# Fused attention, soft mixture and MLP on one core: another order of the first attention steps, and unused products at the MLP's head

## The chip, the cores and the metric

The kernel runs on one core of a Trainium2 chip. The metric is the device time of one execution in microseconds. Three timed executions of the kernel before gave 385.59 us as their median (385.49 to 385.93). One further execution was recorded by the hardware profiler; all rows below come from it.

## What is computed

The reference chains three parts in float32: sliding-window attention over 4 batches of 8 heads and 576 tokens, a soft mixture of 8 experts with 32 slots, and an MLP with a leaky activation.

```python
# attention: window 128, head bias slopes[h] * -|i - j|
scores = np.where(mask, q @ k.T / 8 + bias, -1e9)
attn = softmax(scores)                      # + 1e-9 in the denominator
x = (attn @ v)                              # laid out as (2304 tokens, 512)
# soft mixture
logits = x @ phi                            # (2304, 32)
slot_input = softmax_over_tokens(logits).T @ x
slot_out[e] = relu(slot_input[e] @ w1[e]) @ w2[e]     # 8 experts, 4 slots each
x = softmax_over_slots(logits) @ slot_out
# MLP
h = x @ w_in                                # (2304, 2048)
out = np.maximum(0.01 * h, h) @ w_out       # (2304, 512)
```

## The kernel before, in words

All engines run instruction streams written out by hand, joined by semaphores; nothing is planned by a tool. The order of statements in each engine's function is the order on that engine.

**Attention** is a pipeline of NSU = 40 steps. A step `s` holds two query tiles of 128 rows, each for a pair of heads (two heads per pair, 16 pairs over all batches). Its work passes through four engines. TensorE multiplies q by k into a score bank (`scores(s)`, L535); VectorE subtracts the bias, masks and takes the row minimum (`mask`, L1191); ScalarE takes the exponentials (`exps`, L945); TensorE transposes the probabilities two steps later (`turn_probs(s)`, LAG_T = 2, L559); ScalarE copies them out of PSUM (`copy_probT`, L953); TensorE weighs the values three steps later (`weigh_values(s)`, LAG_PV = 3, L581 and L592). VectorE then divides and saves x (`save`, four steps later), and TensorE transposes x for the logits five steps later (`turn_x`, L609). Each product of float32 operands stands in the trace as two instructions.

`turn_probs(s)` waits for the exponentials of step s and for the copies of step s-1, since both use the same two PSUM banks. `scores(s)` for s of 2 and more waits until step s-2 has been masked. SyncE issues all loads of q, k and v in the order of their use; the load of the first q and k is cut, so that the first step can begin on a part of them. The bias tables are built on VectorE: that of head pair 0 before the loop (`build_bias(0)`, L1170), the others at the step in which the pair first comes, so that pair 1's is built in front of the masks of step 2.

**Unused products at the start.** TensorE's stream begins with `keep_busy(6)` (L673), six products of a zeroed 128x128 tile into `logit_bank`, whose result nothing reads, and after the scores of steps 0, 1 and 2 come two, two and one more (L676 to L677). They are line L670 in the trace.

**Experts.** After the last step come the logits, the slots' inputs, `experts_up` (L749), `turn_hidden` (L763) and `experts_down` (L774); they work on 32 slot rows in four column groups. ScalarE and VectorE meanwhile build the stack of combination weights `c_stack` (float32 split into two parts; `c_lo_done` counts the last of its parts).

**The MLP's head.** ScalarE copies the experts' sums into `so_part` (L1057), TensorE joins the parts and transposes them (L793), `project(0)` multiplies them by the first quarter of w_in (L807), ScalarE and VectorE split the result into `g_stack` (L1066, L1371), and `first_block` starts the dense part: `up` (L823) forms h for 384 tokens at a time, ScalarE and VectorE apply the leaky activation and split it into g_hi and g_lo, and three products per 128 tokens (L847, later L836 to L838) add it into the output banks.

Of the kernel before, what the change touches and what calls it, by code (L numbers as in the profile page):

```python
# [9 lines left out]
def build(nc, q, k, v, phi, w1, w2, w_in, w_out, out):  # L10
# [33 lines left out]
    with ctx:  # L44
# [113 lines left out]
        p_copied = sem("p_copied")  # L158
        p_copied_late = sem("p_copied_late")
# [169 lines left out]
        def p_copies(s, i):  # L329

            return 2 * s + i + 1 if s < NSU - 3 else 2 * (NSU - 3) + s - (NSU - 3)
# [188 lines left out]
        def _(pe):  # L520
# [19 lines left out]
            def wait_copied(s, i):  # L540
                late = late_copies(s, i)
                if late is None:
                    pe.wait_ge(p_copied, p_copies(s, i))
                else:
                    pe.wait_ge(p_copied_late, late)
# [50 lines left out]
            def turn_x(s):  # L596
                pe.wait_ge(x_saved, s + 1)
                if s < X_LATE:
                    pe.wait_ge(p_copied, min(2 * (s + LAG_X - LAG_T), NG_T))
                    if s >= 1:  # L600
                        pe.wait_ge(xT_copied, s)
                else:
                    pe.wait_ge(masked, units_before(NG_T - 2))
                    pe.wait_ge(xT_copied, s - 1)
# [62 lines left out]
            def keep_busy(n):  # L667

                for i in range(n):
                    nc.tensor.matmul(logit_bank[:, 0:P], x_odd[:, 0, 0:P], x_odd[:, 0, P:2 * P], start=True, stop=True)  # L670

            pe.wait_ge(zeros_ready, 1)
            keep_busy(6)  # L673
            for s in range(NSU):
                scores(s)
                if s < 3:  # L676
                    keep_busy([2, 2, 1][s])  # L677
# [110 lines left out]

            pe.wait_ge(d_sums_inverted, 1)
# [59 lines left out]
            def first_block():  # L849

                pe.wait_ge(c_lo_done, C_PARTS)
# [85 lines left out]
        def _(act):  # L937
# [53 lines left out]
            for s in range(NSU - 1):  # L991
                if s >= LAG_T:
                    copy_probT(s - LAG_T, 0)
                if s >= LAG_X:
                    copy_xT(s - LAG_X)
                if s >= LAG_T:
                    copy_probT(s - LAG_T, 1)
# [144 lines left out]
        def _(dve):  # L1142
# [76 lines left out]

            dve.wait_ge(prob_zeroed, 1)  # L1220
# [48 lines left out]
            def copy_probT(s, i):  # L1269
                dve.wait_ge(p_turned, step(s)[i][0] + 1)  # L1270
                dve.wait_ge(weighed, s - 1)
                src, dst = p_turned_of(s, i)
                nc.vector.tensor_copy(dst, src).then_inc(p_copied_late, 1)

            for s in range(NSU):
                if s >= LAG_PV + 1:
                    save(s - LAG_PV - 1)
                for i, (g, n, t) in enumerate(step(s)):
                    if 0 < n < HP and g % QT == 0:
                        build_bias(n)  # L1280
                for i in range(2):
                    mask(s, i, 0)
                    mask(s, i, 1)
                if of_batch(s, 1) is not None:
# [216 lines left out]
```

## Time and profile before

| | before |
|---|---|
| median of three timed executions | 385.59 us (385.49 to 385.93) |
| the profiled execution, device time | 384.78 us |
| its span, first to last instruction | 383.0 us |
| TensorE matmuls busy | 376.3 us, 98% of the span, 3509 instructions |
| TensorE weight loads busy | 289.1 us, 75% |
| VectorE busy | 220.8 us, 58% |
| ScalarE busy | 198.6 us, 52% |
| GpSimd busy | 11.9 us, 3% |
| chain that ended last | 97% TensorE |

The device time exceeds the span by 1.78 us in the same execution. Matmuls are pipelined, so a busy time adds up the stretches in which at least one is in flight; it doesn't mean the array at its peak. Lines such as L535 are those of the kernel before.

### The profile page before, as it was taken

Reading aid. Unit: us, or ns where it says so; the run is one execution under the profiler, and the core shown is the slowest. Engines: PE = TensorE matmul, PEld = TensorE weight load, DVE = VectorE, ACT = ScalarE, POOL = GpSimd, SP = SyncE. Lnnn points to the kernel's source line nnn. Section 1 sums busy time; section 2 is a strip of 40 time slices with the busy share of each in tenths; the row PEclk is TensorE's granted clock in tenths of the full one; section 3 lists DMA queues with packets and bytes.
Section 4 is the critical chain, followed back from the end, with each engine's and each line's share of the span. In section 5 each row is a group of like instructions: output and inputs, shape, how many; then the busy total and the mean of one; then the engine's idle time right before and its main releaser. Section 6 shows DMA issues by size and latency. Waiting matters only on the chain.

```text
span 383.0 us, 9329 instructions
## 1 busy us (share of the span) xinstructions
PE 376.3 (98%) x3509; PEld 289.1 (75%) x3509; DVE 220.8 (58%) x738; ACT 198.6 (52%) x531; POOL 11.9 (3%) x46
## 2 busy tenths in 40 slices
PE   8999999999999999799999999999999999999996
PEld 7788878868886333477788888888888888888885
DVE  6766766665675582398756444644554464446443
ACT  4888778768772151586644334433443344334431
POOL 1200000000000100111100000000000000000000
DMA  7698788778999999950002000200020001002002
GB/s 252 250 346 302 256 312 289 248 297 274 407 428 418 429 426 411 414 217 0 3 0 82 2 2 0 84 0 0 2 82 1 3 26 56 2 0 82 3 1 82
DMA packets 16109, 62.09 MB, mean 162 GB/s; under 512 B 2112, under 2 KB 2880, under 8 KB 12096
## 3 DMA queue, kind: packets, MB, share of 16 engines
q1 hardware_dynamic: 15776, 61.20, 42.0%
q8 instruction: 28, 0.46, 0.5%
q10 hardware_dynamic: 288, 0.30, 0.2%
q14 instruction: 17, 0.14, 0.1%
HBM read 56.77 MB, written 4.72 MB: 161 GB/s over the span
## 4 chain that ended last, share of the span: by engine, by line
PE 97%; DVE 1%; ACT 1%; issue 1%; DVEq 0%; ACTq 0%
PE bank L836 11%; PE bank L838 10%; PE bank L837 10%; PE bank L535 6%; PE turned L559 6%; PE bank L592 6%; PE turned L837 6%; PE turned L838 5%; PE turned L836 5%; PE bank L581 5%; PE bank L823 4%; PE turned L774 4%; PE bank L749 4%; PE turned L609 3%; PE bank L847 2%; PE bank L670 1%
## 5 line engine op out<-in xcount | busy, mean ns | idle before, releaser
L1435 DVE SCALAR_TENSOR_TENSOR g_sb<-bank,h_sb 128x384 f32<-128x384 f32 x93 | 51.8, 557 | 93.4 <-ACT h_sb L1112 93.2
L1112 ACT COPY h_sb<-bank 128x384 f32<-128x384 f32 x93 | 44.5, 478 | 117.6 <-PE bank L823 117.4
L836 PE MATMUL bank<-w_hi,g_hi 128*128 128x512 f32 x178 | 70.0, 394 | 0.1
L838 PE MATMUL bank<-w_hi,g_lo 128*128 128x512 f32 x178 | 70.1, 394 | 0.0
L837 PE MATMUL bank<-w_lo,g_hi 128*128 128x512 f32 x178 | 69.9, 393 | 0.0
L945 ACT ACTIVATE prob<-prob,row_min 128x192 f32<-128x192 f32 (+1 forms) x144 | 52.0, 440 | 4.3 <-DVE row_min L1191 4.3
L1442 DVE TENSOR_TENSOR g_lo<-g_sb,g_hi 128x384 fp32r<-128x384 f32 x93 | 51.0, 549 | 0.1
L1117 ACT CAST g_hi<-g_sb 128x384 fp32r<-128x384 f32 x93 | 48.0, 516 | 0.5 <-DVE g_sb L1435 0.5
L953 ACT COPY probT<-turned 128x384 f32<-128x384 f32 (+1 forms) x76 | 33.3, 443 | 19.5 <-PE turned L559 18.4
L836 PEld LDWEIGHTS bank<-w_hi,g_hi 128*128 128x128 f32 x178 | 33.4, 188 | 9.2 <-DVE g_lo L1442 1.9
L838 PEld LDWEIGHTS bank<-w_hi,g_lo 128*128 128x128 f32 x178 | 33.4, 188 | 7.0
L837 PEld LDWEIGHTS bank<-w_lo,g_hi 128*128 128x128 f32 x178 | 33.4, 187 | 3.9
L837 PE MATMUL turned<-w_lo,g_hi 128*128 128x512 f32 x92 | 36.0, 392 | 0.0
L838 PE MATMUL turned<-w_hi,g_lo 128*128 128x512 f32 x92 | 36.0, 391 | 0.0
L836 PE MATMUL turned<-w_hi,g_hi 128*128 128x512 f32 x92 | 35.8, 389 | 0.0
L535 PE MATMUL bank<-qk 64*64 64x192 f32 (+2 forms) x576 | 34.7, 319 | 0.0
L823 PE MATMUL bank<-c_stack,g_stack 128*128 128x384 f32 x96 | 32.5, 339 | 1.3 <-DVE g_stack L1371 1.3
L1191 DVE CUSTOM_DVE_ANT_0 prob<-bank,bias_first 128x192 f32<-128x192 f32 (+2 forms) x108 | 29.9, 329 | 2.7 <-PE bank L535 2.5
L592 PE MATMUL bank<-v,probT 64*64 64x65 f32 x512 | 27.2, 225 | 0.0
L559 PE MATMUL turned<-ident,prob 128*128 128x128 f32 x192 | 26.8, 276 | 0.0
L592 PEld LDWEIGHTS bank<-v,probT 64*64 64x64 f32 x512 | 21.6, 133 | 3.5 <-issue 1.3
L1199 DVE TENSOR_SCALAR den_eps<-bank 128x4 f32<-128x4 f32 (+1 forms) x40 | 6.4, 160 | 30.0 <-PE bank L592 29.9
(175 smaller groups left out, 463.4 us busy)
## 6 DMA issues: line engine op xcount, KB each, us to landing
slot<-in_moe_w_dram SPq DMA_DIRECT2D x22, 1024.0 KB, 8.1
slot<-in_moe_w_dram SPq DMA_DIRECT2D x5, 2048.0 KB, 13.1
v<-in_v_dram SPq DMA_DIRECT2D x16, 325.0 KB, 4.3
qk<-in_q_dram SPq DMA_DIRECT2D x15, 288.0 KB, 4.1
qk<-in_k_dram SPq DMA_DIRECT2D x15, 288.0 KB, 4.9
slot<-in_moe_w_in_dram SPq DMA_DIRECT2D x4, 1024.0 KB, 15.0
out_dram<-o_sb SPq DMA_DIRECT2D x5, 768.0 KB, 3.6
slot<-in_moe_w_out_dram SPq DMA_DIRECT2D x7, 512.0 KB, 18.2
```

What stands on the lines that cost most here:

```text
L535: last = nc.tensor.matmul(score_bank[2 * (s % 2) + u][part, i * KEYS + a:i * KEYS + z], qk[n % NB][head, 0, q0:q0 + HALF], qk[n % NB][head ...
L559: last = nc.tensor.transpose(probT_bank[i][:, c * P:(c + 1) * P], src[:, c * P:(c + 1) * P], ident[:, :])
L592: last = nc.tensor.matmul(o_view[part, i, h, :], probT[keys, s % 2, i, at:at + HALF], v_one[n % NB][keys, kt, h, :], start=t == QT - 1 and ...
L823: nc.tensor.matmul(bank[6 + f % 2][:, 0:GW], g_stack[:, f * P:(f + 1) * P], c_stack[:, bass.ds(grp * GW, GW)], start=True, stop=True).then ...
L836: nc.tensor.matmul(acc, hi, w_hi[:, f, :], start=(f == 0), stop=False)
L837: nc.tensor.matmul(acc, hi, w_lo[:, f, :], start=False, stop=False)
L838: last = nc.tensor.matmul(acc, lo, w_hi[:, f, :], start=False, stop=(f == FT - 1))
L945: last = nc.scalar.activation(view, view, ACT.Exp, bias=row_min[:, s % 3, 2 * i + u:2 * i + u + 1], scale=-1.0)
L1112: nc.scalar.copy(h_sb[:, f % 2, :], bank[6 + f % 2][:, 0:GW]).then_inc(h_copied, 1)
L1117: nc.scalar.copy(g_hi[:, lf % NR2, :], g_sb[:, lf % 2, :]).then_inc(ghi_done, 1)
L1435: nc.vector.scalar_tensor_tensor(out=g_sb[:, f % 2, :], in0=bank[6 + f % 2][:, 0:GW], scalar=0.01, in1=h_sb[:, f % 2, :], op0=ALU.mult, op ...
L1442: nc.vector.tensor_tensor(g_lo[:, lf % NR2, :], g_sb[:, lf % 2, :], g_hi[:, lf % NR2, :].bitcast(f32), ALU.subtract).then_inc(glo_done, 1)
```

## The change

The steps at the start: the five unused products after the scores of steps 0, 1 and 2 are gone, the six ahead of step 0 stay. Pair 1's bias table is built ahead of the loop. The copies of step 0's transposed probabilities go from ScalarE's step 2, where they stood ahead of that step's exponentials, to VectorE's step 2, behind its masks; they count on a semaphore of their own, and the other counts are lowered by two.

At the MLP's head: seven unused products of 128 by 512 elements from `c_stack` into `bank[2]`, two ahead of the joins (L793) and five behind `project(0)`, ahead of the first `up`. The wait for `c_lo_done` moves from the first block to ahead of the first two.

```diff
         def p_copies(s, i):
-            return 2 * s + i + 1 if s < NSU - 3 else 2 * (NSU - 3) + s - (NSU - 3)
+            return 2 * s + i - 1 if s < NSU - 3 else 2 * (NSU - 3) + s - (NSU - 3) - 2
...
             def wait_copied(s, i):
                 late = late_copies(s, i)
-                if late is None:
+                if s == 0:
+                    pe.wait_ge(p_copied_first, i + 1)
+                elif late is None:
...
-                    pe.wait_ge(p_copied, min(2 * (s + LAG_X - LAG_T), NG_T))
+                    pe.wait_ge(p_copied, p_copies(s + LAG_X - LAG_T - 1, 1))
...
             pe.wait_ge(zeros_ready, 1)
-            keep_busy(6)
+            keep_busy_first(6)
             for s in range(NSU):
                 scores(s)
-                if s < 3:
-                    keep_busy([2, 2, 1][s])
...
             experts_down(3)
 
+            def keep_busy(n):
+                for i in range(n):
+                    nc.tensor.matmul(bank[2][:, :], c_stack[:, TAIL:TAIL + P], c_stack[:, TAIL:S], start=True, stop=True)
+
+            pe.wait_ge(c_lo_done, C_PARTS)
+            keep_busy(2)
             pe.wait_ge(d_sums_inverted, 1)
...
             def first_block():
-                pe.wait_ge(c_lo_done, C_PARTS)
+                keep_busy(5)
                 up(0, 0, 0)
...
             for s in range(NSU - 1):
-                if s >= LAG_T:
+                if s > LAG_T:
                     copy_probT(s - LAG_T, 0)
                 if s >= LAG_X:
                     copy_xT(s - LAG_X)
-                if s >= LAG_T:
+                if s > LAG_T:
                     copy_probT(s - LAG_T, 1)
...
+            build_bias(1)
             dve.wait_ge(prob_zeroed, 1)
...
             def copy_probT(s, i):
                 dve.wait_ge(p_turned, step(s)[i][0] + 1)
-                dve.wait_ge(weighed, s - 1)
+                if s >= 2:
+                    dve.wait_ge(weighed, s - 1)
                 src, dst = p_turned_of(s, i)
-                nc.vector.tensor_copy(dst, src).then_inc(p_copied_late, 1)
+                nc.vector.tensor_copy(dst, src).then_inc(p_copied_late if s else p_copied_first, 1)
...
-                    if 0 < n < HP and g % QT == 0:
+                    if 1 < n < HP and g % QT == 0:
                         build_bias(n)
                 for i in range(2):
                     mask(s, i, 0)
                     mask(s, i, 1)
+                if s == LAG_T:
+                    copy_probT(0, 0)
+                    copy_probT(0, 1)
```

## Rows read from the trace of the kernel before

**Rows 1.** The page: the chain that ended last, shares of the span by engine.

```profile
PE 97%; DVE 1%; ACT 1%; issue 1%; DVEq 0%; ACTq 0%
```

**Rows 2.** Stretches: length, busy PE, PEld, DVE, ACT, POOL (instructions), clock, DMA, GB/s.

```profile
0.00:5.00 5.00, 3.81 (x26) 3.57 (x28) 3.07 (x25) 1.28 (x1) 1.40 (x8) 1.00 0.55 136
...
155.30:160.80 5.50, 3.53 (x74) 2.86 (x74) 1.61 (x7) 3.69 (x15) 0.28 (x1) 1.00 1.03 417
...
172.00:378.00 206.00, 205.92 (x942) 169.85 (x941) 109.79 (x210) 86.20 (x192) 2.31 (x8) 1.00 0.05 20
```

**Rows 3.** Timeline, TensorE, 4 to 12 us: start, length, instruction, count [idle before].

```profile
4.05 1.55 PE L535 MATMUL bank<-qk 64*64 64x192 f32 x16
...
5.53 1.14 PE L670 MATMUL bank<-x_odd 128*128 128x128 f32 x4
...
6.60 0.88 PE L535 MATMUL bank<-qk 64*64 64x192 f32 x16
...
7.41 0.71 PE L670 MATMUL bank<-x_odd 128*128 128x128 f32 x4
...
8.05 0.45 PE L535 MATMUL bank<-qk 64*64 64x64 f32 x8
...
8.43 0.49 PE L670 MATMUL bank<-x_odd 128*128 128x128 f32 x2
...
8.76 0.82 PE L559 MATMUL turned<-ident,prob 128*128 128x128 f32 x6
...
9.51 0.87 PE L535 MATMUL bank<-qk 64*64 64x192 f32 x16
...
10.30 0.87 PE L559 MATMUL turned<-ident,prob 128*128 128x128 f32 x6
...
11.11 0.69 PE L581 MATMUL bank<-v,probT 128*64 128x65 f32 x16
```

**Rows 4.** Timeline, VectorE, 5 to 10 us.

```profile
5.80 0.36 DVE L1191 CUSTOM_DVE_ANT_0 prob<-bank,bias_first 128x192 f32<-128x192 f32 x1 [1.21 <-PE bank L535]
...
7.55 0.36 DVE L1191 CUSTOM_DVE_ANT_0 prob<-bank,bias_first 128x192 f32<-128x192 f32 x1 [0.62 <-PE bank L535]
...
8.67 0.74 DVE L1170 SCALAR_TENSOR_TENSOR bias_first<-rel,slope,outside 128x192 f32<-128x192 f32 x2
...
9.45 0.22 DVE L1191 CUSTOM_DVE_ANT_0 prob<-bank,bias_first 128x64 f32<-128x64 f32 x1
```

**Rows 5.** Timeline, ScalarE, 6 to 10.2 us.

```profile
6.20 1.44 ACT L945 ACTIVATE prob<-prob,row_min 128x192 f32<-128x192 f32 x4 [3.73 <-DVE row_min L1191]
...
7.95 1.50 ACT L945 ACTIVATE prob<-prob,row_min 128x192 f32<-128x192 f32 x4 [0.31 <-DVE row_min L1191]
...
9.35 0.83 ACT L953 COPY probT<-turned 128x384 f32<-128x384 f32 x2
```

**Rows 6.** Timeline, SyncE's queue: issues of k's rest (pair 0) and k (pair 1).

```profile
1.65 0.42 SPq L382 DMA_DIRECT2D qk<-in_k_dram  x1
...
2.60 0.43 SPq L373 DMA_DIRECT2D qk<-in_k_dram  x1
```

**Rows 7.** DMA view of the same two issues: size, us from issue to landing.

```profile
qk<-in_k_dram SPq DMA_DIRECT2D x1, 128.0 KB, 3.7
...
qk<-in_k_dram SPq DMA_DIRECT2D x1, 288.0 KB, 4.9
```

**Rows 8.** Groups by line and shape, VectorE, 110 to 116 us: busy us, mean ns.

```profile
L1273 DVE COPY probT<-turned 128x384 f32<-128x384 f32 x2 | 1.1, 558 | 0.2 <-PE turned L559 0.2
```

**Rows 9.** Timeline, MLP's head: ScalarE and TensorE, 155 to 160 us.

```profile
155.33 0.65 ACT L1057 COPY so_part<-turned 128x256 f32<-128x256 f32 x2 [6.63 <-PE turned L774]
...
155.85 1.05 PE L793 MATMUL bank<-sel_inv,so_part 128*128 128x32 f32 x8 [0.58 <-ACT so_part L1057]
...
156.84 1.08 PE L807 MATMUL bank<-slot,soT 128*32 128x128 f32 x32
...
159.25 0.41 PE L823 MATMUL bank<-c_stack,g_stack 128*128 128x384 f32 x1 [1.33 <-DVE g_stack L1371]
```

More of the change, by code:

```diff
@@ L158, in build @@
         p_copied = sem("p_copied")
+        p_copied_first = sem("p_copied_first")
         p_copied_late = sem("p_copied_late")
@@ L665, in sum_last, with keep_busy_first @@
                                  start=False, stop=True).then_inc(last_done, 1)
-            def keep_busy(n):
+            def keep_busy_first(n):
                 for i in range(n):
```

## The prediction, made before the change was run

> **What bounds the kernel now.** I read the chain that ended last first, since it says whose work sets the end: 97% of it is TensorE [rows 1]. So what shortens the time must take instructions or idle time from TensorE's own stream. The view by stretches then tells where TensorE isn't busy: 1.2 us in the first five, 2.0 us at the MLP's head, and next to nothing in the 206 us of the dense part [rows 2]. The reader is to see there that a shift gained early is not waited away later: from 5 us to 155 us and from 161 us on TensorE is the engine that is late. The two ends of the change lie at the two places where it isn't, so I read both by the timeline.
>
> **The clock at the start.** The stretch view prints a granted clock of 1.00 for 0 to 5 us too [rows 2], yet equal groups don't take equal time: sixteen score products 1.55 us at 4.05 and 0.88 us at 6.60, four unused products 1.14 us at 5.53 and 0.71 us at 7.41 [rows 3]. That is the lower level (1.2 GHz) up to some 6.6 us and the upper (2.4 GHz) from there. Before the rise TensorE ran products without a longer pause from 4.05 on. This decides what the removed products cost and carries the main rival.
>
> **Part 1, the five unused products of steps 0 to 2.** They stand on TensorE's stream from 5.53 to 6.60 (1.07 us), from 7.41 to 8.05 (0.64) and from 8.43 to 8.76 (0.33): 2.04 us [rows 3]. Not all of it comes back, because they also cover waits. I walk the steps anew:
>
> - Scores of step 1 need the rest of k for pair 0, issued at 1.65 and landed 3.7 later, at 5.35 [rows 6, 7]. With 0.2 us from release to start (the joins start 155.85, the first half of the copy that releases them ends at 155.33 + 0.33 [rows 9]) they start at 5.55, not at 6.60, but at the lower clock: 1.55 us as in step 0, so they end at 7.10, not at 7.48 [rows 3]. Gain 0.38; the clock eats the rest of 1.05.
> - The masks of step 1 then start at 7.15 instead of 7.55; those of step 0, which began at 5.80 and are four of some 0.28 each, are through by 6.93 [rows 4].
> - Scores of step 2: the second tile is the first that needs k of pair 1, issued at 2.60 and landed 4.9 later, at 7.50 [rows 6, 7]. It starts at 7.70 with half of a group of 0.45. This load is what is late next: TensorE idles some 0.5 us in front of it.
> - The transposes of step 0 follow at 8.0 instead of 8.76. Step 0's exponentials end at 6.20 + 1.44 = 7.64 [rows 5], so they don't hold them. Gain 0.76.
> - Scores of step 3 keep their distance of 0.75: 8.75 instead of 9.51 [rows 3]. They wait for the masks of step 1, through at 7.15 + 1.12 = 8.27.
>
> **Part 2, the bias table.** 0.74 us on VectorE, now between the masks of steps 1 and 2 [rows 4]. Ahead of the loop it falls into the 1.21 us for which VectorE sat idle before 5.80, waiting for the first scores; 0.47 us of cover are left. So it costs nothing, and the masks of step 2 start at 8.27 instead of 9.45. What is queued behind it are the masks of step 0 alone. Were that cover gone (scores of step 0 earlier by half a microsecond) each further tenth would be a tenth on all that follows.
>
> **Part 3, the copies of step 0's probabilities.** On ScalarE they ran at 9.35, two in 0.83 us, behind step 1's exponentials, which end at 9.45 [rows 5]. In the new order step 1's exponentials begin at 7.64 and end at 9.14; with the copies behind them as before, or ahead, one delays the other. VectorE has masked step 2 by 8.65 (two short ones), the transposes' halves are ready at about 8.5 and 8.85, and a copy of this shape took it 558 ns [rows 8], against 0.42 on ScalarE. So: 8.66 to 9.22, and to 9.75. Behind them on VectorE stand the masks of step 3, whose scores are in at 9.62; they wait 0.1 us, and have 1.5 us before anybody wants them. The transposes of step 1 can begin at 8.75 + 0.79 = 9.54 [rows 3]; their second half would start near 9.87 and needs the second copy, 9.75 plus 0.1. It just holds: 0.02 us of room. The bounds for this edit: a loss of 0.2 us (both copies one after the other at full 558 and a late start) and a gain of 0.1; I take nothing, since the row is of this very instruction.
>
> **Sum at the start.** The first weighing of values comes at 8.0 + 0.75 + 0.79 + 0.81 = 10.35 instead of 11.11 [rows 3]: 0.76 us earlier. From there on the order is the old one, and every later step follows TensorE.
>
> **Part 4, two unused products ahead of the joins.** One costs 206 us / 942 = 0.22 us in the dense part [rows 2], so two cost 0.44 us. The experts' last products are in at 155.27 (0.58 us before the joins at 155.85), and TensorE is then idle until ScalarE has copied [rows 9]. The last product's stream ends some 0.2 us before its result is in, so the two run from about 155.1 to 155.55 and are hidden by the copy; 0.25 us of cover are left. Without it they would cost 0.44.
>
> **Part 5, five behind the first projection.** 5 x 0.22 = 1.1 us, from about 157.75 to 158.85. The wait of 1.33 us for the split of g ends at 159.25 [rows 9]; cover left 0.3 us. Both sides for parts 4 and 5 together: nothing, or at most 1.54 us if every product pushed the path. The moved wait for c_stack is long met: VectorE had been idle for microseconds. I take 0. A gain at this clock is excluded by the same rows: sixteen pairs of the projection take 1.08 us, and the granted clock of the stretch is 1.00 [rows 2, 9].
>
> **What is shown and what is timed.** By this execution's own clock the sum is 384.78 - 0.76 = 384.02; the same on the median of 385.59 is 384.83. The timed executions ran 0.7 to 1.15 us longer than the profiled one. One reading is a clock that rose later in them. Had it stayed low until 8 us, step 1's scores, all four of the next unused products and half of step 2's scores would have been slow too: 0.67 + 0.43 + 0.2 = 1.3 us more before, of which the new order, idle at 7.1 to 7.7, would feel about 0.6; its gain would be some 1.4. Between 0.76 and 1.4 I lean to the lower end, because it has a row: **0.9 us, 384.7 us**; own range of this case 384.2 to 385.2.
>
> **The rivals.**
> - **The clock rises later (slower).** Place: TensorE, 6.6 to 10.3 us. Without the unused products it pauses at 7.1 to 7.7, and its stream has fewer full 128-row products. If the clock then stays low, step 2's scores (0.34 more), two groups of transposes (0.65 each, from 0.43 for four products [rows 3]) and step 3's scores (0.67) cost 2.3 us against 0.76 gained: 387.1. It decides once the clock is still low at about 9 us, after scores and transposes (0.34 + 0.65 = 0.99). For it: the rise before came right behind the unused products. Against it: in step 1's place real products stand back to back until 7.1. The Trainium skill, "TensorE: Matmul & The Clock Gate", What's actually happening, says that "the default state is throttled, and activity releases the throttle", which speaks against taking activity out here; the trace agrees as far as the lower level stood at the start and the upper came under load. Chance 0.12.
> - **The gain goes into waits.** Place: k of pair 1 and the copies on VectorE. If that load lands 0.4 us later, or the copies start behind a late mask, the transposes of step 1 come at 10.0 or later: gain 0.3 or less, 385.3 to 385.6. For it: margins of 0.02 to 0.1 us. Against: both come from rows. Chance 0.14.
> - **The head's products give time.** If timed executions lost the clock at the head, where TensorE is busy 3.53 of 5.5 us [rows 2], one projection and the first block's products at half speed would cost some 1 to 1.5 us, which the seven products would save: about 383.4. The profiled execution shows none of it. Chance 0.10.
>
> **How the numbers follow.** Forecast 0.64, rivals 0.12, 0.14 and 0.10. The bound for a difference is 0.2% (0.77 us), about what a measurement of this kernel can tell from no change. The forecast lies at its edge (384.82): 0.42 of its 0.64 faster, 0.22 the same. Faster 0.42 + 0.10 = 0.52, same 0.22 + 0.14 = 0.36, slower 0.12. The range takes in the forecast, the swallowed gain and half of the third rival, and leaves out the late clock: 383.7 to 386.0.
>
> **What would show it.** Right: scores of step 1 near 5.55 and still 1.55 us long, those of step 2 split by a pause until 7.7, the first L559 group at 8.0, L581 first at 10.35, the joins (now near 155.1) and the first L823 both earlier by the same 0.76, with the idle time in front of them filled. Wrong: score groups of 1.5 us after 7 us; a first L581 at 10.7 or later; an idle TensorE in a later step that wasn't there; the first L823 later than 2.4 us behind the projection's start at 156.84 less the shift.

## The result, and the profile after

The changed kernel takes 385.06 us as the median of 20 timed executions (383.46 to 390.26), the kernel before 385.67 us (384.94 to 388.74, 20 executions). The ratio on record is 0.996, with a 95% interval of 0.994 to 0.9979; it isn't the quotient of these two medians, which is 0.9984. So it is faster, by 0.6 us on the medians, and by 0.8 to 2.3 us by the interval of the ratio. Executions that took over 1.5% longer than the fastest one of their kernel (four in all, two of them of the kernel before) are left out of the ratios and of the counts of the clock further below, which they would make 46 of 99 and 8 of 104. The forecast was 384.7 us with a range of 383.7 to 386.0.

The one profiled execution of the changed kernel took 385.09 us, its span 383.3 us. That is 0.3 us longer than the profiled execution of before, while the forecast wanted it 0.76 us shorter. The time of the change thus has to be told in three parts: what came at the start, what was taken away later, and what the timed executions hold that the profile of before didn't show.

**The start.** The timeline of TensorE from 4 to 11 us of the changed kernel. The columns are start, length, instruction and count, with the idle time before it in brackets.

```profile
4.05 2.49 PE L536 MATMUL bank<-qk 64*64 64x192 f32 x32
7.02 0.54 PE L536 MATMUL bank<-qk 64*64 64x64 f32 x8 [0.47 <-DVE row_min L1200]
7.49 0.87 PE L562 MATMUL turned<-ident,prob 128*128 128x128 f32 x6
8.29 0.87 PE L536 MATMUL bank<-qk 64*64 64x192 f32 x16
9.09 0.87 PE L562 MATMUL turned<-ident,prob 128*128 128x128 f32 x6
9.90 0.69 PE L584 MATMUL bank<-v,probT 128*64 128x65 f32 x16
```

These answer [rows 3]; L536, L562 and L584 are the L535, L559 and L581 of before. The unused products are gone and a pause of 0.47 us stands in their place. The first weighing of values starts at 9.90, not at the 10.35 of the forecast: 1.21 us earlier than before. VectorE's timeline has the copies of part 3, and the DMA view (size, us from issue to landing) the two loads of [rows 7]:

```profile
8.28 1.02 DVE L1284 COPY probT<-turned 128x384 f32<-128x384 f32 x2
```

```profile
qk<-in_k_dram SPq DMA_DIRECT2D x1, 128.0 KB, 2.9
qk<-in_k_dram SPq DMA_DIRECT2D x1, 288.0 KB, 4.5
```

The loads took 3.7 and 4.9 us in the profile of before and 2.9 and 4.5 us here. The second one sets the start. Issued at 2.59, it landed at 7.09, and the first transposes began 0.40 us later; in all ten profiles without the unused products this distance is 0.39 or 0.40 us.

**A new wait.** From the first transposes on (7.49 us here, 8.76 before) every TensorE product comes 1.21 to 1.29 us earlier than before, until 108 us. There TensorE stands still. The timeline of its stream, 107 to 111 us:

```profile
107.47 0.82 PE L536 MATMUL bank<-qk 64*64 64x192 f32 x13
...
109.89 0.44 PE L612 MATMUL bank<-ident,x_odd 128*128 128x128 f32 x2 [1.61 <-issue]
```

"Issue" means that no semaphore and no transfer in the trace released it. Ahead of this wait the shift against before (the distance between the starts of the same product in the two traces) is -1.29 us, behind it +0.39 us. The whole gain of the start is gone here, and a little more (1.68 us of shift, of which 1.61 us are idle time).

**The MLP's head.** TensorE's timeline answers to [rows 9]; in the lines of the windows view the columns are length, busy time of PE, PEld, DVE, ACT and POOL with instructions, granted clock, DMA share and GB/s, as in [rows 2].

```profile
155.58 0.73 PE L794 MATMUL bank<-c_stack 128*128 128x512 f32 x2
156.24 1.05 PE L802 MATMUL bank<-sel_inv,so_part 128*128 128x32 f32 x8
...
158.24 1.43 PE L794 MATMUL bank<-c_stack 128*128 128x512 f32 x5
159.55 0.45 PE L832 MATMUL bank<-c_stack,g_stack 128*128 128x384 f32 x1
```

```profile
155.30:160.80 5.50, 5.50 (x84) 3.96 (x80) 1.31 (x6) 3.36 (x13) 0.29 (x1) 1.00 1.03 417
```

Both idle stretches are filled: TensorE is busy for 5.50 of 5.5 us instead of 3.53 [rows 2]. The joins start 0.39 us later than before, which is the shift they arrive with, and the first L832 0.30 us later than the first L823 [rows 9]. The seven products push nothing, and the stretch from there to the end is as before: -1.29, +1.68 and -0.09 us add up to the span's +0.3 us.

### The profile page after: what moved, and what is told of

It reads as the page before. It is cut to its first block, busy times and chain, and to the rows that moved or that the text cites. A ratio compares the mean times of both kernels' runs of the same rounds, so it can differ in the third digit from the quotient of the medians.

```text
span 383.3 us, 9321 instructions
## 1 busy us (share of the span) xinstructions
PE 376.5 (98%) x3506; PEld 289.2 (75%) x3506; DVE 221.7 (58%) x740; ACT 198.0 (52%) x529; POOL 12.0 (3%) x46
## 4 chain that ended last, share of the span: by engine, by line
PE 96%; DVE 1%; issue 1%; ACT 1%; DVEq 0%; ACTq 0%
PE bank L845 11%; PE bank L847 10%; PE bank L846 10%; PE turned L562 6%; PE bank L536 6%; PE bank L595 6%; PE turned L846 6%; PE turned L847 5%; PE turned L845 5%; PE bank L584 5%; PE bank L832 4%; PE turned L775 4%; PE bank L750 4%; PE turned L612 3%; PE bank L856 2%
## 5 line engine op out<-in xcount | busy, mean ns | idle before, releaser
L536 PE MATMUL bank<-qk 64*64 64x192 f32 (+2 forms) x576 | 34.8, 322 | 0.5 <-DVE row_min L1200 0.5
L832 PE MATMUL bank<-c_stack,g_stack 128*128 128x384 f32 x96 | 32.5, 339 | 0.0
L562 PE MATMUL turned<-ident,prob 128*128 128x128 f32 x192 | 26.8, 276 | 0.0
```

The source lines that it names most:

```text
L536: last = nc.tensor.matmul(score_bank[2 * (s % 2) + u][part, i * KEYS + a:i * KEYS + z], qk[n % NB][head, 0, q0:q0 + HALF], qk[n % NB][head ...
L562: last = nc.tensor.transpose(probT_bank[i][:, c * P:(c + 1) * P], src[:, c * P:(c + 1) * P], ident[:, :])
L832: nc.tensor.matmul(bank[6 + f % 2][:, 0:GW], g_stack[:, f * P:(f + 1) * P], c_stack[:, bass.ds(grp * GW, GW)], start=True, stop=True).then ...
```

## The experiments

Three questions stood at first. **Start**: the new order gains at the start by itself, or its parts do. **Code**: the stop at 108 us is a fetch of TensorE's own instructions, or it is a transfer of data. **Head**: the seven products are worth nothing, as forecast, or they keep a clock that executions other than the profiled one lose. The ratios given below are those on record, against executions of the kernel before on the same chip, with their 95% intervals. As in the first comparison they aren't the quotients of the medians beside them (e5_moves: 0.9976 on record, 0.9996 from the medians), so only an interval that leaves out 1 is read as a gain.

### One half of the change each

e1_front has the new start and the old head, e2_head the old start and the new head.

```diff
--- e1_front, against the changed kernel
-            pe.wait_ge(c_lo_done, C_PARTS)
-            keep_busy(2)
...
-                keep_busy(5)
+                pe.wait_ge(c_lo_done, C_PARTS)
--- e2_head, against the kernel before: these edits in the other direction
```

> The whole change of the first steps, without the seven products at the head. Theory: the head's products are hidden and give nothing, so this is as fast as the changed kernel, ratio to before 0.996 to 0.998, and the first weighing of values comes 1.1 to 1.3 us earlier than 11.11. Rival (the head's products keep the clock in some executions): slower than the changed kernel by 1 us or more in the median. In its profile TensorE either runs straight through 108 us, with a span near 381.8, or stops there for some 1.6 us, with a span near 383.3.

> The kernel before with the seven products at the head alone. Theory: no change, ratio 0.999 to 1.001; the distance from the first projection (L807) to the first up (L823) stays 2.3 to 2.4 us. Rival (the head's products give time): ratio 0.996 to 0.998.

Measured: e1_front 385.37 us, ratio 0.9965 (0.9937 to 0.9992), e2_head 385.53 us, ratio 0.9985 (0.9957 to 1.0014), before 386.55 us. In their profiles e1_front's first weighing came at 10.14, e2_head's at 11.15, and the stop near 109 us was there for 1.06 us in e1_front and not at all in e2_head. So the earlier weighing belongs to the start: 0.97 us against the first profile, where 1.1 to 1.3 was expected. Of the two halves the start alone has an interval clear of no change. The half with the head has one that spans it, and the two intervals overlap.

### The unused products of the start alone, and the moves alone

e3_fillers only takes the five products out of the kernel before. e5_moves has the products, the old head and all moves to VectorE.

```diff
--- e3_fillers, against the kernel before
-                if s < 3:
-                    keep_busy([2, 2, 1][s])
--- e5_moves, against e1_front
+                if s < 3:
+                    keep_busy_first([2, 2, 1][s])
```

> The kernel before without the five unused products after the scores of steps 0 to 2, and nothing else: bias table and copies stay where they were. Theory: most of the gain at the start needs only this, but ScalarE and VectorE then hold it: bias table between the masks of steps 1 and 2 (0.74 us) does not lie on TensorE's path, the copies behind step 1's exponentials do; first weighing of values at 10.2 to 10.5 against 11.11, ratio 0.998. Rival (clock stays low without them): score groups of 1.5 us behind 7 us, and a ratio above 1.001.

> The bias table and the copies of step 0 moved as in the change, but the five unused products after the scores of steps 0 to 2 kept, and none at the head. Theory: with these products in place TensorE's own stream sets the start, so the moves give at most 0.1 us: first weighing of values at 11.0 to 11.2, ratio 0.999 to 1.001; no stop near 108 us, since no instruction is missing ahead of it. Rival (the moves carry the gain): first weighing at 10.4 or earlier, ratio 0.997.

Measured: e3_fillers 386.04 us against 386.55, 0.9982 (0.9961 to 1.0002); e5_moves 386.93 us against 387.08, 0.9976 (0.995 to 1.0003). The times don't part them, the timelines do. The first is e3_fillers, the second e5_moves:

```profile
7.78 0.87 PE L559 MATMUL turned<-ident,prob 128*128 128x128 f32 x6
8.58 0.87 PE L535 MATMUL bank<-qk 64*64 64x192 f32 x16
9.52 0.89 PE L559 MATMUL turned<-ident,prob 128*128 128x128 f32 x6
10.34 0.69 PE L581 MATMUL bank<-v,probT 128*64 128x65 f32 x16
```

```profile
11.04 0.63 PE L584 MATMUL bank<-v,probT 128*64 128x65 f32 x14
```

The moves alone leave the weighing where it was, at 11.04, as expected; that e5_moves would have no stop near 108 us wasn't so (0.28 us). Taking out the products alone brings it to 10.34, and 0.14 us are lost between the scores at 8.58 and the transposes at 9.52, which stand 0.94 apart and not 0.80 as in the changed kernel. In e7_fillers_pad, the same start once more, the trace names the releaser, the copy on ScalarE:

```profile
9.48 0.90 PE L559 MATMUL turned<-ident,prob 128*128 128x128 f32 x6 [0.36 <-ACT probT L953]
```

The moves to VectorE take out that loss. The first weighing over all profiles: 11.11, 11.15, 11.04 and 10.83 with the unused products in place (mean 11.03), 10.34 and 10.31 without them and without the moves, and 9.88 to 10.32 in the eight profiles of the new order (mean 10.07). So 0.7 us come from taking out the products, next to nothing from the moves by themselves, and 1.0 us from both.

### Is the stop at the place of an instruction?

The count of instructions says where it stands. In each of the ten profiles that have it, the wait lies in front of TensorE's 4034th instruction of the trace (weight loads and products counted), whatever line this is; 4034 lies 256 behind 3778. The waits view of four kernels (line waited, releaser, total, times, longest): e8_pad_late, e6_w2_late, e7_fillers_pad and e12_before_again.

```profile
PE bank L612 <- issue: 1.3, 1, 1.3
```

```profile
PE bank L610 <- issue: 1.9, 1, 1.9
```

```profile
PE bank L535 <- issue: 0.9, 1, 0.9
```

```profile
PE bank L535 <- issue: 0.3, 1, 0.3
```

In e1_front and e10_after_again the view puts this wait down to VectorE's x_odd, which ended at 108.76 and 110.12, after TensorE had gone idle, but 0.8 us before it went on (109.59 and 110.93). A release starts it some 0.2 us later elsewhere, so x_odd may hold a part of these two stops and not their end. The place in the count is the same, and I take them as the same stop.

There are more of these waits, and all stand at such a place. After the first 12 us the fourteen profiles have 16 idle times of TensorE above 0.05 us that no semaphore or transfer explains, these two included, and every one lies in front of instruction 4034 or a whole number of 256 ahead of it: 2498, 3522 or 3778 (or one instruction further, where the trace has the weight load at the place and the idle time ahead of its product). e10_after_again has three of them. Its first two, and the one of e5_moves at 3522:

```profile
68.73 0.52 PE L624 MATMUL bank<-xT,phi_sb 128*32 128x128 f32 x11 [0.37 <-issue]
...
103.56 0.27 PE L595 MATMUL bank<-v,probT 64*64 64x65 f32 x2 [0.44 <-issue]
```

```profile
96.83 0.45 PE L595 MATMUL bank<-v,probT 64*64 64x65 f32 x8 [0.17 <-issue]
```

So the stop isn't tied to one place in the program. It was seen at four of the places where a block of 256 instructions begins, from 68 to 111 us, and at no other place.

The page of the changed kernel gives the transfers of code, "instruction", a queue of their own (packets, MB, share):

```profile
q8 instruction: 28, 0.46, 0.5%
```

0.46 MB in 28 packets are 16.4 KB each, one for every 256 of TensorE's 7281 instructions. One of them lies just ahead of the resumption. The DMA view of two stretches of 1.1 us each, of the changed kernel (107.6 to 108.7) and of e9_loads_late (106.0 to 107.1):

```profile
q8 instruction: 1, 0.02, 5.5%
```

```profile
q8 instruction: 1, 0.02, 6.0%
```

In the 5.6 us before it, from the entry into the block at instruction 3778 at 102.0 us, the changed kernel moved none on this queue. TensorE resumes 2.2 to 2.5 us after the packet's start, in all ten profiles with the stop, and behind the packets of the two earlier places too (66.39 and 68.73 us in e10_after_again, 94.52 and 96.83 in e5_moves). The Trainium skill, "Runtime: NRT & Kernel Launch", Instruction fetch mechanics, has engines fetch code in blocks of 16 KiB, 256 instructions each, at a cost that is "mostly hidden"; the size agrees with these rows (256 counted, 16.4 KB), the cost doesn't at these places.

### Moving the boundary

The change takes 20 TensorE instructions out ahead of this place. e4_pad and, once more, e11_pad_again put back 20 waits that are long met; e7_fillers_pad does it to e3_fillers; e8_pad_late puts them behind the place, and so leaves the stop alone but tests whether waits as such do something.

```diff
--- e4_pad and e11_pad_again, against the changed kernel
             keep_busy_first(6)
+            for _ in range(20):
+                pe.wait_ge(zeros_ready, 1)
--- e7_fillers_pad: the same lines behind keep_busy(6) of e3_fillers
--- e8_pad_late: the same lines behind experts_up(0) of the changed kernel
```

> The changed kernel with 20 waits that are already met on TensorE's stream behind the six first products, in their shadow: as many instructions as the five removed products had (a weight load and a matmul, twice each). Theory (TensorE's code block is fetched behind the load of w2 for expert 1, and the 20 missing instructions moved the fetch behind that load's start): the block's fetch near 104.6 us comes ahead of that load again, no stop near 108 us, span near 381.8, ratio to before 0.9955 to 0.997. Rival (the stop comes or not by chance in any kernel): stops as often as in the changed kernel; the median stays at its 385.06.

> The kernel before without the five unused products, with 20 waits already met in the shadow of the first six products (they become ten instructions in the trace of the padded changed kernel). Theory: no stop near 108 us (it was 1.3 us with the same kernel unpadded), and what is left is the gain of the removed products alone, some 0.5 us behind step 30 against 1.2 for the whole new order: span 382.4 to 382.6, ratio 0.997 to 0.999. Rival (chance): the stop stays, span 384.0.

> The changed kernel with the same 20 waits, but behind the first experts' products (near 128 us), after the place of the stop. Theory: the stop near 108 us stays, since the block that is missed begins at the same instruction; span 383.3 to 384.2, like the changed kernel, and slower than the kernel padded at the start by 1 to 2 us. Rival (the waits help in themselves, or chance): no stop, span near 382.

> The changed kernel padded at the start once more (ten instructions more ahead of the stop's place). Theory (alignment): no stop again, fetch some 3 us after the entry. Rival (chance, or the chip): a stop, as the padded kernel without fillers had one of 0.9 us.

Measured: e4_pad 384.98 us, 0.9956 (0.9931 to 0.9981), no stop; e11_pad_again 384.62 us, 0.9953 (0.9933 to 0.9974), a stop of 0.66 us; e7_fillers_pad 386.18 us, 0.998 (0.9953 to 1.0008), a stop of 0.93 us; e8_pad_late 385.41 us, 0.9975 (0.9945 to 1.0005), a stop of 1.32 us. Two of the four expectations failed: e7_fillers_pad and e11_pad_again were to have no stop. The trace counts only ten instructions for the 20 waits, so the padding gives back half of what the change took out. The six profiles with 20 instructions fewer ahead of the place and the first w2 load where it was (the changed kernel, e1_front, e3_fillers, e6_w2_late, e8_pad_late, e10_after_again) have stops of 1.05 to 1.87 us, the three padded ones, with ten fewer, 0, 0.66 and 0.93, and the four with the old count (before, e2_head, e5_moves, e12_before_again) 0, 0, 0.28 and 0.27. It isn't the time at which TensorE gets there: e3_fillers entered the block at 102.93 us, between before (102.77) and e5_moves (103.18), and has 1.32. So the position goes with the length of this stop. But e4_pad and e11_pad_again are one kernel and show 0 and 0.66, so the position alone doesn't set it.

### What delays the fetch

Near this place the loads of the experts' second weights are issued (w2, 2 MB each), and the time from TensorE's entry into the block (instruction 3778) to the start of its 16 KB packet goes with the stop:

| profile | packet starts, us after entry | stop (idle), us | shift lost there, us |
|---|---|---|---|
| before, e4_pad | 3.1 | 0 | 0 |
| e2_head | 3.3 | 0 | 0 |
| e9_loads_late | 3.7 | 0 | 0 |
| e5_moves, e12_before_again | 4.5 | 0.28, 0.27 | 0.76, 0.76 |
| e11_pad_again | 4.6 | 0.66 | 1.04 |
| e7_fillers_pad | 4.9 | 0.93 | 1.30 |
| e1_front, e10_after_again | 5.1 | 1.06, 1.05 | 1.13, 1.12 |
| e3_fillers, e8_pad_late | 5.2 | 1.32, 1.32 | 1.39, 1.39 |
| changed kernel | 5.7 | 1.61 | 1.68 |
| e6_w2_late | 6.0 | 1.87 | 1.93 |

The last column is the step of the shift against the first profile of before across the place. It is the whole cost; the idle time is less, since without a stop a product starts before the one ahead of it has ended, and in some profiles its neighbours came late too. The block itself lasts 5.8 to 6.0 us. So a packet that starts by 3.7 us costs nothing and one that starts at 4.5 us or later costs part of what it is late. e6_w2_late lets the second w2 load wait until the last masks; e9_loads_late moves both loads a wait later.

```diff
--- e6_w2_late, against the changed kernel
-            sp.wait_ge(scored, last_step(NPAIR - 2) + 1)
-            sp.wait_ge(masked, units_before((NPAIR - 1) * QT))
+            sp.wait_ge(scored, NSU)
+            sp.wait_ge(masked, units_before(NG_T))
             sp.wait_ge(weighed, last_step(NPAIR - 3) + 1)
             load_w2(1)
-            sp.wait_ge(scored, NSU)
-            sp.wait_ge(masked, units_before(NG_T))
--- e9_loads_late, against the changed kernel
-            load_w2(0)
             sp.wait_ge(scored, last_step(NPAIR - 2) + 1)
...
-            load_w2(1)
+            load_w2(0)
             sp.wait_ge(scored, NSU)
             sp.wait_ge(masked, units_before(NG_T))
+            load_w2(1)
```

> The changed kernel with the load of w2 for expert 1 (2 MB) issued only when all scores and masks are done, some 4 us later. Theory (the code block's fetch waits in the DMA rings behind that load): the fetch starts near 104.9 us again, no stop of TensorE near 108 us, span near 381.9, ratio 0.9955 to 0.997. Rival (the fetch itself is asked for late because of where its block begins): the stop of 1.4 to 1.9 us stays.

> The changed kernel with the loads of w2 for experts 0 and 1 each issued one wait later: expert 0's (2 MB) some 4 us later, at the place of expert 1's, and expert 1's behind the last scores and masks. So some 2 MB instead of 4 MB are outstanding when TensorE enters the block of instructions that ends at the stop. Theory (the fetch of the next code block waits among outstanding loads): the fetch begins 1.5 to 3 us after that entry, not 5 to 6, no stop near 108 us; the median over executions falls below the changed kernel's by 0.5 to 1.5 us. Rival (the delay doesn't depend on what is outstanding): fetch 5 us after the entry and a stop of 1 us or more.

e6_w2_late: 385.95 us, 0.9969 (0.9946 to 0.9991). Its second w2 load was issued at 110.31, after the code packet had started (108.56), and the stop was the longest of all, 1.87 us. That the code waits behind that one load is refuted. e9_loads_late: 384.65 us, 0.9966 (0.9943 to 0.9988), no stop; its packet started 3.7 us after the entry, where 1.5 to 3 was expected. Its place, to be read against the changed kernel's above:

```profile
107.90 0.82 PE L536 MATMUL bank<-qk 64*64 64x192 f32 x13
108.65 0.44 PE L612 MATMUL bank<-ident,x_odd 128*128 128x128 f32 x2
```

SyncE's queue shows the issues of the two w2 loads as one line that begins with the first, in the changed kernel and then in e9_loads_late:

```profile
100.92 4.25 SPq L407 DMA_DIRECT2D slot<-in_moe_w_dram  x2
```

```profile
105.28 5.18 SPq L407 DMA_DIRECT2D slot<-in_moe_w_dram  x2
```

Worked out from the issues and the packets, 2.0 MB of loads were issued and not yet moved as e9_loads_late's TensorE entered the block, against 3.9 to 4.3 MB in all the others. The late issue fits a code fetch that shares the DMA engines with loads already queued. But it is one profile, and its 3.7 us are later than the 3.1 and 3.3 of three others with 4 MB queued. Nor do the queued bytes explain why before's packet started at 3.1 in one execution and at 4.5 in another (4.19 and 4.18 MB).

The other places cost time as well. Over all of them, from 12 to 155 us, the shift grew by 0, 0.23, 1.11 and 1.36 us in the four profiles with the old count (before, e2_head, e12_before_again, e5_moves), by 0, 1.07 and 2.12 in the padded ones, by 1.22 to 2.45 in the six with 20 instructions fewer (1.68 in the changed kernel, 2.43 in e10_after_again), and by 0 in e9_loads_late. So the first profile of before, which all of this is held against, is one of the lucky ones of its kernel.

### Both kernels once more

> The changed kernel once more, beside the variants on the same chip. Theory (the missing 20 instructions make the fetch late): a stop of 1 us or more near 108 us, fetch 5 to 6 us after the entry. Rival (chance from execution to execution): any length, none included. The granted clock stays above 0.997 in at least 10 of its 12 executions.

> One more look at the kernel before. Alignment theory: no stop of TensorE near 109 us. Chance: a stop there in some executions, this one perhaps. Its mean granted clock is 1.00, or near 0.991 to 0.996 with a slow stretch behind 160 us; about half of its executions so far were of the second kind.

e10_after_again, the changed kernel: 385.51 us, 0.9991 (0.9964 to 1.0019), first weighing at 10.19, a stop of 1.05 us (and the two earlier ones), span 384.5. The mean clock was above 0.997 in 11 of its 12 executions, where at least 10 were expected. Its interval spans no change where that of the first comparison doesn't. e12_before_again, the kernel before, one execution: 387.67 us, span 385.9. The line of the cores has the mean granted clock, and the windows view of the stretches around the head and behind it shows where it fell:

```profile
core 0: 385.9 us, clock 0.991
```

```profile
155.30:160.80 5.50, 3.58 (x53) 2.20 (x49) 0.85 (x3) 2.62 (x10) 0.29 (x1) 0.88 1.02 416
159.00:160.00 1.00, 0.00 (x0) 0.00 (x0) 0.58 (x3) 0.94 (x5) 0.00 (x0) 0.74 1.05 418
161.00:165.00 4.00, 4.00 (x38) 3.16 (x31) 2.53 (x7) 2.06 (x10) 1.04 (x2) 0.50 0.99 397
165.00:167.00 2.00, 2.00 (x8) 1.63 (x8) 1.90 (x4) 1.89 (x5) 0.00 (x0) 0.67 0.96 385
```

The granted clock is 0.50 from 161 to 165 us: the level of 1.2 GHz. Its 0.74 from 159 to 160 puts the fall near 159.5 (an estimate: half a microsecond at 1.00, half at 0.50), while TensorE stood idle. In its timeline the joins, the split's product behind its wait, the second projection and the first block's products:

```profile
156.69 1.05 PE L793 MATMUL bank<-sel_inv,so_part 128*128 128x32 f32 x8 [0.58 <-ACT so_part L1057]
...
160.10 0.66 PE L823 MATMUL bank<-c_stack,g_stack 128*128 128x384 f32 x1 [1.33 <-DVE g_stack L1371]
160.69 1.94 PE L807 MATMUL turned<-slot,soT 128*32 128x128 f32 x32
162.56 1.65 PE L847 MATMUL bank<-w_hi,g_hi 128*128 128x512 f32 x3
```

The second projection, which takes 1.08 us in the first profile of the changed kernel (at 159.93), takes 1.94 us here. Before the clock fell TensorE did what it did in [rows 9], where the clock held: 0.58 us of idle time, narrow products, and the fall came within the idle time of 1.33 us. Against the first profile of before, this one is 0.84 us late ahead of the head and 2.88 us behind it: 2.0 us lost. e5_moves, which also has the old head, shows it too, +1.22 and +3.3:

```profile
161.00:165.00 4.00, 4.00 (x38) 3.19 (x38) 2.53 (x7) 1.89 (x9) 1.09 (x3) 0.50 1.01 403
```

How often this comes is to be had from the mean granted clock that each timed execution records. It was 0.991 in both of these profiles and 0.999 or more in the other twelve. At 0.997 or less were:

| head | executions |
|---|---|
| kernel before (three chips) | 44 of 97 |
| new start, old head: e1_front, e3_fillers, e5_moves, e7_fillers_pad | 22 of 48 |
| with the seven products: the changed kernel, e2_head, e4_pad, e6_w2_late, e8_pad_late, e9_loads_late, e10_after_again, e11_pad_again | 6 of 102 |

By chip the kernel before had 11 of 33, 20 of 35 and 13 of 29, the kernels with the seven products beside it 1 of 24, 4 of 24 and 1 of 35 (0 of 19 in the first comparison). In the kernel before the executions with the lower clock have medians of 387.43, 387.93 and 387.05 us, the others 386.01, 385.87 and 385.64: 1.4 to 2.1 us. So 45% of its executions were longer by some 1.7 us, 0.8 us in the mean, and with the seven products 6% have the lower clock. That the products keep the clock is shown by these counts; the mean tells that it fell, and the place is known from the two profiles alone. The 0.8 us is worked out from them: e2_head's own interval spans no change, and for the 20 executions of before in the first comparison no clock is on record.

## Why the prediction was right, and where it wasn't

The forecast of 384.7 us lies 0.36 us from the measured 385.06, inside the range, and the sign was right. But the sum that gave it left out two terms, the stops at code blocks and the clock at the head, that are each as large as the gain it forecast or larger, and they nearly cancelled. That the number came out is luck; the mechanism was right for the start alone (in us):

| term | forecast | shown |
|---|---|---|
| start: first weighing of values earlier | 0.76 (0.9 in the timed ones) | 1.2 in the profile, 1.0 as the mean |
| stops at code blocks | none | -1.68 and -2.43 in its two profiles, 0 and -1.11 in before's |
| head: lost clock avoided | 0 (rival, chance 0.10) | 0.8 in the mean |
| head: distance from projection to first MLP product | 0 | 0.09 |

With 1.0 us for the start these make anything from a loss of 0.5 to a gain of 1.3 us, 0.4 with the mean of each pair. The medians differ by 0.6 us, but the interval of the ratio allows 0.8 to 2.3 us, of which the terms reach the lower end alone. e10_after_again, the same kernel, has an interval from 1.4 us gained to 0.7 us lost (0.9964 to 1.0019 of 386.61), which they fit. The weakest of the terms are the stops: they are known from two profiles of each kernel, and how long they are in the timed executions isn't.

**Part 1, the five products: the mechanism was right, the size was off.** Scores of step 1 came at the end of step 0's without a pause and at the lower clock in part, and scores of step 2 stood behind an idle TensorE, as the walk had it. e9_loads_late happened to have a landing of pair 1's k as late as before's (7.52), and from there on it follows the walk within 0.1 us (the changed kernel's pause of 0.47 us was the wait for step 0's masks; that for the load came behind it, ahead of the second tile):

```profile
7.65 0.33 PE L536 MATMUL bank<-qk 64*64 64x64 f32 x4 [0.34 <-DMA qk<-in_k_dram]
7.92 0.87 PE L562 MATMUL turned<-ident,prob 128*128 128x128 f32 x6
...
10.32 0.39 PE L584 MATMUL bank<-v,probT 128*64 128x65 f32 x6
```

Forecast for these three were 7.70, 8.0 and 10.35. The mis-sized term is that landing: 7.50 in the forecast, 7.09 in the changed kernel (4.5 us of transfer instead of 4.9). The 0.41 us are nearly all of the 0.45 by which the weighing came ahead of the forecast, since the transposes follow the landing by 0.40 and the weighing follows the transposes by 2.41 in every profile of the new order. Two more terms of the walk were off and cost nothing, because TensorE stood idle behind them: the first landing (4.59 instead of 5.35), and the rise of the clock, near 6.0 instead of 6.6 us. The landing differs between executions of one kernel: before had 7.52 once and 6.85 the other time. In before it hardly matters, since the unused products cover it (its weighing at 11.11 and 10.83 follows the clock, whose rise came at 6.3 to 6.6 and near 5.9 us), and in the new order it decides. The walk took one execution's arrival time as a constant.

**Part 2, the bias table: right.** It cost nothing, and VectorE still sat idle ahead of step 0's masks, 0.58 us where 0.47 was forecast:

```profile
5.83 0.36 DVE L1200 CUSTOM_DVE_ANT_0 prob<-bank,bias_first 128x192 f32<-128x192 f32 x1 [0.58 <-PE bank L536]
```

**Part 3, the copies: right, with more room than forecast.** They took 0.51 us each (1.02 for two) where 0.56 was taken, and began at 8.28, where 8.66 was forecast. e3_fillers shows what they are for: with the copies on ScalarE 0.14 us is lost ahead of the second transposes.

**Parts 4 and 5, the products at the head: the cost was right, the benefit wrong.** They cost nothing. The failed step is "a gain at this clock is excluded by the same rows". The rows showed that this one execution kept its clock; they couldn't exclude that others lose it, and 44 of 97 did. The right reading stood among the rivals, at 0.10. The timed executions ran 0.7 to 1.15 us longer than the profiled one; the prediction read that as a clock that rises later at the start and took its own bonus from it. No profile of the fourteen has a rise later than 6.6 us. Nor does the clock at the head explain it: 385.49 to 385.93 us is what later executions of before took with the higher clock (medians 385.64 to 386.01). Stops at code blocks, none in that profile and 1.11 us in the second one, would have the size; no run shows that they are the cause.

**The early shift: wrong.** "A shift gained early is not waited away later" holds for every wait that the profile of before showed, and the prediction named what would prove it wrong, "an idle TensorE in a later step that wasn't there". It was there, at 108 us, and took 1.68 us of shift where 0.76 were forecast to be kept. The resource that became late, the fetch of the program's own code, has no idle time in before's profile to be read from.

**The rivals.** That the clock stays low and costs 2.3 us: refuted, since in all ten profiles without the unused products the first transposes follow one another at 0.11 us, as they do in before. That the gain goes into waits: refuted for the waits it named, and right in outcome for one it didn't. That the head's products give time: true of the clock, and worth 0.8 us in the mean by the counts, where 1 to 1.5 us was put on an execution that loses its clock (2.0 us in the two profiles, 1.4 to 2.1 between the medians). By e2_head's time alone it isn't clear of noise.

**What stays open.** What delays the code packet from 3.1 to 4.5 us in one and the same kernel, and how often each execution has the stop: each profile is one execution, and the timed ones record no stop. Whether the position of the boundary or its neighbourhood of loads weighs more: padding gave 0, 0.66 and 0.93, no padding 1.05 to 1.87, later loads 0, and at the earlier places kernels of the old and of the new order both stopped. Behind 200 us, where no edit reaches and TensorE never stands still, the shift still grew by up to 0.8 us in single profiles (e1_front +0.15 to +0.91), for a reason that no run shows. The padded changed kernel (384.98 and 384.62 us) and e9_loads_late (384.65 us) have lower medians than the changed kernel, but their intervals (0.9931 to 0.9981, 0.9933 to 0.9974, 0.9943 to 0.9988) overlap its own (0.994 to 0.9979, and 0.9964 to 1.0019 the second time), so that they beat it isn't shown. What the seven products do was tested only together, two and five, so which of them keeps the clock is open too.

## What to carry to other kernels

One profile is one execution. When the timed executions are longer, look at the mean granted clock of every timed one before any step is costed at nothing, and take a second profile: here the second one of the same kernel had stops at code blocks and a fallen clock that the first one didn't have. A thin stretch of narrow products and pauses in front of a long dense one can be worth filling with unused products in its idle time, even when the one profile shows the full clock. Where an order waits for a landing that it used to cover, the landing's scatter becomes that of the order. And a change in the number of instructions moves the places at which the program's own code has to be there: "issue" waits that lie whole multiples of 256 of TensorE's instructions apart are the sign of it.

## What the runs showed of the hardware

- TensorE can stop where a block of its own code begins, when that block's transfer starts late: all 16 unexplained idle times behind 12 us stand at four places that are multiples of 256 instructions apart. Near 108 us they are 1.05 to 1.87 us in the changed order with the loads in place, beside loads that moved 411 to 426 GB/s from 100 to 112 us in all fourteen profiles. The packet takes 0.96 to 1.11 us there, and TensorE goes on 2.2 to 2.5 us after its start.
- The clock can fall from 2.4 to 1.2 GHz within an idle time of only 1.3 us, behind one of 0.6 us and narrow products: in e12_before_again and e5_moves, and not in other profiles with the same idle times (before, e1_front, e3_fillers, e7_fillers_pad). By the mean clock it fell in 44 of 97 executions of the kernel before and in 6 of 102 with the idle times filled.
- At the start of every profile the granted clock is printed as 1.00, while equal groups of products show half speed up to a point between 4.3 and 6.6 us that differs from profile to profile: sixteen score products take 1.55 us at 4.05 in before and 0.88 us at 6.60, and 0.92 us already at 4.06 in e1_front. The groups show it, the clock's row doesn't.
- The first loads land at times that differ between executions of one kernel: k of pair 1 at 7.52 and 6.85 us in before, at 7.09 and 7.38 us in the changed kernel, issued at 2.59 or 2.60 us each time.
